# Two seams of a fused attention and two-layer kernel: the hand-over between the layers, and the last block with its stores

### What does this kernel compute?

```python
def _attn_ref(q, k, v):              # (8, 8, 576, 64) each
    k_p = k.reshape(B, H, Sp, pool, D).mean(axis=3)       # pool = 8
    v_p = v.reshape(B, H, Sp, pool, D).mean(axis=3)
    scores = scale * np.matmul(q, k_p.transpose(0, 1, 3, 2))
    ...                              # softmax over the pooled keys
    return np.matmul(attn, v_p)

def _moe_ref(x, w_in, w_out):        # (4608, 512), (512, 2048), (2048, 512)
    h = x @ w_in
    g = np.where(h > 0.0, h, np.exp(np.minimum(h, 0.0)) - 1.0)
    return g @ w_out

def _moe2_ref(x, w_in, w_out, a, b):
    h = x @ w_in
    h2 = h * h
    P = a[0] + a[1] * h + a[2] * h2 + a[3] * h2 * h
    Q = 1.0 + np.abs(b[0]) * np.abs(h) + np.abs(b[1]) * h2
    return (P / (Q + 1e-06)) @ w_out

def reference(...):                  # heads joined into 512 columns between the first two
    return _moe2_ref(_moe_ref(_attn_ref(q, k, v)...)...)
```

### Which lines change?

- In the last unit of the first layer, ACT does `x2_evict` ahead of the logarithm and the exponential of the second block of layer two; before, it did it after them.
- The last block (`f` = 15) of the last tile is worked as two halves of 256 tokens, numbered LAST and LAST + 1 and in two different `hid` banks. Its down part takes token groups 0 and 1 first, with all three products, and then 2 and 3; each group signals its end by itself.
- The last four banks are copied by ACT (0 and 2) and DVE (1 and 3); ACT issues the stores of 0 and 2 from its own queue, SP those of 1 and 3.

In the hunks left out, the operations on `q_b`, `p_b`, `r_b`, `g_b`, `gb_hi` and `gb_lo` take the columns `part(t)` and the bank `hid_b(t, f)`, and POOL splits one more half.

```diff
...
@@ -274,6 +276,18 @@
     def step_no(b, half, f):
         return b * 32 + (16 * half + f)
+
+    NS = NTB * NF
+    LAST = NS - 1
+
+    def part(t):
+
+        if isinstance(t, int) and t >= LAST:
+            return slice((t - LAST) * (TB // 2), (t - LAST + 1) * (TB // 2))
+        return slice(0, TB)
+
+    def hid_b(t, f):
+        return hid[(f + (3 if isinstance(t, int) and t > LAST else 2)) % 4]
     block = nc.Block()
     with block:
@@ -439,8 +453,9 @@
                 tile(jj * 2, 0)
                 tile(jj * 2 + 1, 1)
             tile(NTB - 1, 0)
-            for i in range(4):
-                store_out(NTB - 1, i)
+            for n, i in enumerate((1, 3)):
+                sp.wait_ge(out_last, n + 1)
+                sp.dma_start(out_rows[4 * (NTB - 1) + i], out_sb[:, i, :]).then_inc(out_out[i], 16)
             for i in range(4):
                 sp.wait_ge(out_out[i], 16 * NTB)
@@ -581,6 +596,34 @@
                     last = mm(acc[i][:], gb_lo[f // 2 % 2][:, f % 2, i * P:(i + 1) * P], w_hi[:, f, DM:],
                               start=False, stop=(f == NF - 1))
                 last.then_inc(acc_b, 1)
+
+            def up_b_last(par):
+
+                f = NF - 1
+                for t in (LAST, LAST + 1):
+                    pe.wait_ge(m_done, t - 3)
+                    cs = part(t)
+                    n = 0
+                    for c in range(KT):
+                        for w, x in ((w_hi, xb_hi), (w_lo, xb_hi), (w_hi, xb_lo)):
+                            last = mm(hid_b(t, f)[:, cs], w[:, f, c * P:(c + 1) * P], x[par][:, c, cs],
+                                      start=(n == 0), stop=(n == 3 * KT - 1))
+                            n += 1
+                    last.then_inc(hb_psum, 1)
+
+            def down_b_last():
+
+                f = NF - 1
+                for h in range(2):
+                    pe.wait_ge(gb_hi_done, LAST + h + 1)
+                    for i in (2 * h, 2 * h + 1):
+                        g = gb_hi[f // 2 % 2][:, f % 2, i * P:(i + 1) * P]
+                        mm(acc[i][:], g, w_hi[:, f, DM:], start=False, stop=False)
+                        mm(acc[i][:], g, w_lo[:, f, DM:], start=False, stop=False)
+                    pe.wait_ge(gb_lo_done, LAST + h + 1)
+                    for i in (2 * h, 2 * h + 1):
+                        mm(acc[i][:], gb_lo[f // 2 % 2][:, f % 2, i * P:(i + 1) * P], w_hi[:, f, DM:],
+                           start=False, stop=True).then_inc(acc_last, 1)
             def unit(b, half):
                 known = isinstance(b, int)
@@ -638,11 +681,16 @@
                 known = isinstance(j, int)
                 first, last = known and j == 0, known and j == NTB - 1
                 for f in range(NF):
-                    if f + LAGB < NF:
+                    if last and f + LAGB == NF - 1:
+                        up_b_last(par)
+                    elif f + LAGB < NF:
                         up_b(j, par, f + LAGB, j * NF + (f + LAGB), first=first)
                     elif not last:
                         up_b(j + 1, 1 - par, f + LAGB - NF, j * NF + (f + LAGB))
-                    down_b(j, f, j * NF + f, first=first)
+                    if last and f == NF - 1:
+                        down_b_last()
+                    else:
+                        down_b(j, f, j * NF + f, first=first)
             tile(0, 0)
             tile(1, 1)
...
@@ -771,10 +823,9 @@
                         read_b(f + ELAG - NF, f + ELAG - NF)
                         if f == NF - 1:
                             gb_split_hi(0, 0)
+                            x2_evict(PAIRS, 0)
                         seed_ln(f + ELAG - NF, f + ELAG - NF)
                         seed_exp(f + ELAG - NF, f + ELAG - NF)
-                        if f == NF - 1:
-                            x2_evict(PAIRS, 0)
                     else:
                         exponent(t, f)
                     if not last:
@@ -843,15 +894,22 @@
                 first, last = known and j == 0, known and j == NTB - 1
                 for f in range(NF):
                     t = j * NF + (f + ELAG)
-                    if not (last and f >= NF - ELAG):
-                        read_b(t, f + ELAG)
-                    if not (last and f > NF - ELAG):
-                        gb_split_hi(t - 1, f + ELAG - 1)
+                    if last and f == NF - 1 - ELAG:
+                        read_b(LAST, NF - 1)
+                        gb_split_hi(LAST - 1, NF - 2)
+                        read_b(LAST + 1, NF - 1)
+                        for n in (LAST, LAST + 1):
+                            seed_ln(n, NF - 1)
+                            seed_exp(n, NF - 1)
+                        for n in (LAST, LAST + 1):
+                            gb_split_hi(n, NF - 1)
+                        break
+                    read_b(t, f + ELAG)
+                    gb_split_hi(t - 1, f + ELAG - 1)
                     if f == 0 and not first:
                         out_evict(j - 1)
-                    if not (last and f >= NF - ELAG):
-                        seed_ln(t, f + ELAG)
-                        seed_exp(t, f + ELAG)
+                    seed_ln(t, f + ELAG)
+                    seed_exp(t, f + ELAG)
                     if first and f < WREST:
                         split_w_hi(2 * NF - WREST + f)
                     if not last and f in X_STEPS:
@@ -867,7 +925,12 @@
                 tile(jj * 2, 0, jj)
                 tile(jj * 2 + 1, 1, jj)
             tile(NTB - 1, 0)
-            out_evict(NTB - 1)
+            for n, i in enumerate((0, 2)):
+                act.wait_ge(acc_last, i + 1)
+                act.wait_ge(out_out[i], 16 * (NTB - 1))
+                nc.scalar.mul(out_sb[:, i, :], acc[i][:], -1.0).then_inc(out_done, 1)
+                act.wait_ge(out_done, 4 * (NTB - 1) + n + 1)
+                act.dma_start(out_rows[4 * (NTB - 1) + i], out_sb[:, i, :]).then_inc(out_out[i], 16)
         @block.vector
...
@@ -1128,8 +1194,14 @@
             def tile(j):
                 known = isinstance(j, int)
                 for f in range(NF):
-                    if not (known and j == NTB - 1 and f >= NF - ELAG):
-                        slot_b(j * NF + (f + ELAG), f + ELAG)
+                    if known and j == NTB - 1 and f == NF - 1 - ELAG:
+                        for n in (LAST, LAST + 1):
+                            denominator(n, NF - 1)
+                            powers(n, NF - 1)
+                        for n in (LAST, LAST + 1):
+                            rational(n, NF - 1)
+                        break
+                    slot_b(j * NF + (f + ELAG), f + ELAG)
                     if known and j == 0 and 1 <= f <= WREST:
                         split_w_lo(2 * NF - WREST + f - 1)
@@ -1139,6 +1211,10 @@
                 tile(jj * 2)
                 tile(jj * 2 + 1)
             tile(NTB - 1)
+            for i in (1, 3):
+                dve.wait_ge(acc_last, i + 1)
+                dve.wait_ge(out_out[i], 16 * (NTB - 1))
+                nc.vector.tensor_scalar(out_sb[:, i, :], acc[i][:], -1.0, None, ALU.mult).then_inc(out_last, 1)
         @block.gpsimd
...
```

More of the change, by code:

```diff
@@ L259, in build @@
     acc_b = sem("acc_b")
+    acc_last = sem("acc_last")
+    out_last = sem("out_last")
     out_done = sem("out_done")
@@ L730, in read_b @@
                 if not isinstance(t, int) or t >= 2:
[L731 to L735, removed]
+                    act.wait_ge(gb_done, LAST - 1 if isinstance(t, int) and t > LAST else t - 1)
+                cs = part(t)
+                h = hid_b(t, f)[:, cs]
+                nc.scalar.activation(q_b[:, f % 2, cs], h, ACT.Square)
+                nc.scalar.activation(r_b[:, f % 2, cs], h, ACT.Abs, scale=coef[:, 4:5]).then_inc(den_in, 1)
+                nc.scalar.activation(p_b[:, f % 2, cs], h, ACT.Identity, bias=coef[:, 2:3],
                                      scale=coef[:, 3:4]).then_inc(hb_read, 1)
@@ L740, in seed_ln @@
                 act.wait_ge(q_done, t + 1)
-                nc.scalar.activation(r_b[:, f % 2, :], q_b[:, f % 2, :], ACT.Ln, bias=ln_bias[:],
+                cs = part(t)
+                nc.scalar.activation(r_b[:, f % 2, cs], q_b[:, f % 2, cs], ACT.Ln, bias=ln_bias[:],
                                      scale=LN_SCALE).then_inc(ln_done, 1)
@@ L747, in seed_exp @@
                 act.wait_ge(p3_done, t + 1)
-                nc.scalar.activation(hid[(f + 2) % 4][:], r_b[:, f % 2, :], ACT.Exp, bias=exp_bias[:],
+                cs = part(t)
+                nc.scalar.activation(hid_b(t, f)[:, cs], r_b[:, f % 2, cs], ACT.Exp, bias=exp_bias[:],
                                      scale=-1.0).then_inc(seed_done, 1)
@@ L754, in gb_split_hi @@
                     act.wait_ge(acc_b, t - 3)
-                nc.scalar.copy(gb_hi[f // 2 % 2][:, f % 2, :], g_b[:, f % 2, :]).then_inc(gb_hi_done, 1)
+                cs = part(t)
```

(21 more changed lines are left out.)

### What does the profiler show before the change?

How to read it: one execution, slowest core, us unless ns; L and a number is a source line. 1 busy time by engine, 2 the same in 40 slices (tenths; PEclk the granted TensorE clock), 3 DMA queues, 4 the chain that set the end, 5 groups by cost and what they waited for, 6 DMA issues and landing times. The chain is left out here.

```text
span 1760.3 us, 30248 instructions
## 1 busy us (share of the span) xinstructions
PE 1730.1 (98%) x10400; PEld 1573.3 (89%) x10400; DVE 1254.2 (71%) x2209; ACT 940.3 (53%) x1752; POOL 533.0 (30%) x529
## 2 busy tenths in 40 slices
PE   6899999999999999999999999999999999999998
PEld 5899999999999999999998878888888888888887
DVE  6876776667766677567646878777777777777775
ACT  3434333333333333333346777676767676767675
POOL 2333333333233333233323333232322222222222
PEclk8999999999999999999999999999999999999999
DMA  8432432323323333243234000000101010101000
GB/s 221 123 78 65 90 79 68 86 62 91 72 66 89 71 83 78 57 98 65 55 115 152 1 18 31 22 27 13 36 2 47 0 48 1 48 0 48 0 25 24
DMA packets 269605, 103.75 MB, mean 59 GB/s; under 512 B 221344, under 2 KB 245920, under 8 KB 269472
## 3 DMA queue, kind: packets, MB, share of 16 engines
q1 hardware_dynamic: 269472, 102.09, 22.2%
HBM read 69.90 MB, written 32.15 MB: 58 GB/s over the span
## 5 line engine op out<-in xcount | busy, mean ns | idle before, releaser
L1183 POOL TENSOR_TENSOR ga_lo<-g_a,ga_hi 128x288 fp32r<-128x288 f32 x256 | 214.7, 839 | 605.5 <-ACT ga_hi L712 605.5
L1192 POOL TENSOR_TENSOR gb_lo<-g_b,gb_hi 128x512 fp32r<-128x512 f32 x144 | 189.4, 1315 | 533.6 <-ACT gb_hi L755 533.6
L527 PE MATMUL hid<-xa_hi,w_hi 128*128 128x288 f32 x1024 | 307.6, 300 | 6.0 <-DVE w_lo L878 4.9
L527 PE MATMUL hid<-xa_hi,w_lo 128*128 128x288 f32 x1024 | 302.3, 295 | 0.0
L527 PE MATMUL hid<-xa_lo,w_hi 128*128 128x288 f32 x1024 | 301.9, 295 | 0.0
L706 ACT ACTIVATE e_a<-e_a 128x288 f32<-128x288 f32 x256 | 113.6, 444 | 323.8 <-DVE e_a L986 323.1
L540 PE MATMUL acc<-ga_hi,w_hi 128*128 128x288 f32 x1024 | 280.1, 295 | 0.0
L541 PE MATMUL acc<-ga_hi,w_lo 128*128 128x288 f32 x1024 | 279.9, 295 | 0.0
L577 PE MATMUL acc<-w_hi,gb_hi 128*128 128x512 f32 x576 | 228.3, 396 | 3.7 <-ACT x_sb L720 2.5
L562 PE MATMUL hid<-xb_hi,w_hi 128*128 128x512 f32 x576 | 227.7, 395 | 0.0
L578 PE MATMUL acc<-w_lo,gb_hi 128*128 128x512 f32 x576 | 227.2, 394 | 0.0
(11 more groups left out here) (122 smaller groups left out, 3337.7 us busy)
## 6 DMA issues: line engine op xcount, KB each, us to landing
p_t<-prob_t SPq DMA_DIRECT2D x135, 96.0 KB, 2.1
pt_lo<-p_t SPq DMA_DIRECT2D x45, 288.0 KB, 2.8
x_t<-x_sb SPq DMA_DIRECT2D x64, 144.0 KB, 2.0
xb_lo<-x_t SPq DMA_DIRECT2D x9, 1024.0 KB, 5.0
out<-out_sb SPq DMA_DIRECT2D x36, 256.0 KB, 2.0
q_raw<-in_q SPq DMA_DIRECT2D x240, 36.0 KB, 1.9
kv_raw<-in_k SPq DMA_DIRECT2D x32, 256.0 KB, 3.9
kv_raw<-in_v SPq DMA_DIRECT2D x64, 128.0 KB, 3.5
```

The source lines that it names most:

```text
L527: last = mm(hid[f % 2][:, 0:UN], w[:, f, c * P:(c + 1) * P], x[half][:, c, :], start=(n == 0), stop=(n == 3 * KT - 1))
L1183: nc.gpsimd.tensor_tensor(ga_lo[:, f % 2, :], g_a[:, f % 2, :], ga_hi[:, f % 2, :].bitcast(F32), ALU.subtract).then_inc(ga_lo_done, 1)
L1192: nc.gpsimd.tensor_tensor(gb_lo[f // 2 % 2][:, f % 2, :], g_b[:, f % 2, :], gb_hi[f // 2 % 2][:, f % 2, :].bitcast(F32), ALU.subtract).the ...
```

### How long did it take before?

| what | value |
|---|---|
| time, median of 3 runs (lowest to highest) | 1765.02 us (1764.67 to 1765.37) |
| the profiled execution: its own time, its span | 1762.04 us, 1760.3 us |
| PE busy | 1730.1 us, 98% |
| DVE busy | 1254.2 us, 71% |
| ACT busy | 940.3 us, 53% |
| POOL busy | 533.0 us, 30% |
| DMA | 103.75 MB, mean 59 GB/s |
| matmul up, second layer (L562, 128x512) | 1728 matmuls, 393 to 395 ns each |

### Faster or slower?

The edit hardly moved the run time (-0.18%).

The changed kernel takes 1763.20 us (median of 15 executions, 1759.03 to 1764.17), the kernel before 1765.24 us (15 executions, 1764.67 to 1766.26). Between the medians that is 2.0 us, or 0.12%. The measured ratio, 0.9982 with a 95% interval of 0.9974 to 0.9990, follows the means (1762.05 us and 1765.30 us): 3.2 us, or 0.18%. The two differ because the times of the changed kernel fall in two groups.

What follows compares the result with a forecast made beforehand. TensorE was taken to bound the kernel almost everywhere (98% busy). 1765.0 us less 0.3 at the seam and 1.4 at the end gave 1763.3 us, range 1761.4 to 1764.6.

Steps and rivals of the forecast that it cites:

- 0.3 us at the seam of the layers: From the first to the second layer: of about 4 us TensorE gets ahead, only the ACT/DVE chain's own 0.3 us stays.
- 1.4 us at the end: After the last block: two banks finished early, the other two copied side by side, last store issued about 1.4 us earlier.
- The halves' cost: Last block of the last tile: its half-width matmuls cost about 0.1 us, by allowance; net gain there 1.3 to 1.5 us.
- The half clock behind the seam: Behind TensorE's 2.50 us idle time at the seam: granted clock 0.50, estimated to cost another 1.4 us.
- the 4 us: TensorE's lead from the seam, about 4 us, nearly all lost again inside the same tile; if it survived, 1759.5 us.
- The feared way to slower: New pauses at blocks 7 and 8 drop the clock, late second half stalls TensorE at the end: 1766 us; slower, chance 0.03.

### Why was the prediction right?

The forecast was 1763.3 us, 1761.4 to 1764.6, with no change beyond 0.2% as the likeliest; the kernel measured 1763.20 us against 1765.24 us. Its sum, 0.3 us at the seam of the layers and 1.4 us at the end, is what executions of like matmul pace show: the slower cluster of the changed kernel has a median of 1763.57 us, 1.67 us below the kernel before.

That the median met the forecast to 0.1 us is luck in part. The forecast knew nothing of two clusters. 7 of the 15 times, from 1759.03 to 1760.95, lie below its whole range, and 1763.20 us is the lowest of the other 8; with one more time in the faster cluster the median would have been 1760.95 us, outside the range. The two terms of the sum are what was right.

- **Main cause: the end of the kernel.** With the last block worked in halves and the copies and stores shared out, and the seam as before, the kernel took 1764.10 us against 1765.66 us, 1.56 us less; 1.4 us was forecast. From the end of TensorE's last matmul to the end of the span passed 5.1 us before and 3.6 us after, since the stores start that much earlier.
- **How the end gains.** The forecast said that the last store is issued 1.4 us earlier and that half of the stored data has left by then. Issuing ended 2.55 us behind TensorE's end before (1757.71) and 1.09 us behind it after (1759.32), 1.46 us earlier. About 43% had left by then, but about 38% before as well (338 and 363 GB/s in the windows after, 111 and 406 GB/s before), so that this share is hardly a difference between the two. The data leave in one stretch of about 2.7 us at full DMA in both kernels; in the changed one it began at about 1758.1, as TensorE ended at 1758.23, and before some 1.5 us behind TensorE's end. It could begin earlier because bank 0 was finished and its copy begun 1.59 us ahead of TensorE's end; before, the copies began 0.04 us behind it. In the kernel before, DMA was already full from the first store on, so copying banks side by side or a second queue would by themselves hardly have moved the end; that is argued from the windows, and neither was tried alone.
- **The halves' cost was right.** The 24 narrow matmuls up took from 1744.04 to 1746.92, 2.88 us, against 2.79 us for twelve wide ones: 0.09 us more, where the forecast allowed 0.1. TensorE did not wait in the last block.
- **The seam: the pause goes, the gain does not stay.** The pause of 2.50 us was removed, and TensorE then waited 1.50 us at block 7 and 1.61 us at block 8 for casts of the ACT/DVE chain, which had moved by only 0.3 us, as the forecast said. Tile 1 began 0.31 us earlier; with the seam alone changed it was 0.25 us, against 0.3 us forecast. That the chain takes the gain back was shown by making it lighter: with five VectorE operations left out, the same move brought tile 1 forward by 3.87 us, the pause and a half clock together.
- **The half clock behind the seam** was read as a cost of 1.4 us. The profiled execution did pay it (4.23 us for a group of 12 matmuls that otherwise takes 2.80 us), but lost nothing by it at tile 1: an execution with the same 2.50 us pause and no half clock reached tile 1 after 97.58 us, one with it after 97.59 us, and ACT's copies set tile 1 in both. The forecast lost nothing by this reading, since it let nearly all of the 4 us be taken back. The Trainium skill (TensorE: Matmul & The Clock Gate, Part 1) says that the watcher which lowers the clock runs free of the kernel. The traces fit that: the same 2.50 us pause met 0.50 in two executions and 1.00 in a third.
- **The feared way to slower did not come:** the profiled execution kept its clock at 1.00 through the two new pauses of 1.50 and 1.61 us. What a half clock there would cost, no run shows.
- **Not foreseen: two paces.** In the second layer a block takes 5.566 us in some executions and 5.594 us in others, which moves the whole time by about 3 us, more than the change itself. The faster cluster held 7 of 15 executions of the changed kernel, 3 of 11 with the seam alone, 1 of 11 with the end alone, and none of 15, 2 of 29 and 3 of 15 of the kernel before in three sets. The difference between the medians, 2.0 us in place of 1.7 us, contains some of that, and the 3.2 us between the means contain about 1.5 us of it. What picks the pace is open. A half-clock stretch does not decide it: with pauses of 4.0 and 5.7 us put in, the clock fell to 0.50 and the pace behind it stayed at 5.59 us. Whether the change itself makes the faster pace more frequent is not settled by these counts: 7 of 15 against none of 15 speak for it, but with the old seam and the five VectorE operations left out it was 4 of 10.

### What carries over to other kernels?

Before you count a removed pause as a gain, follow the engines that feed the waiting one: where they run their own chain without waiting for it, what stays is how far the chain moves. The next hand-overs say where the rest is returned: here one had 0.3 us of slack, and at another TensorE already waited 1.24 us. At a kernel's end, count from the first store to the end: when the last stores fill the DMA (406 and 412 GB/s here), finishing part of the output early is what shortens the tail. When single executions fall in clusters, compare within a cluster and compare distances inside the traces; two profiled spans can point the wrong way, as they did here.

### What was not expected of the hardware?

- Wide matmuls have two paces at the same granted clock of 1.00: 5.566 / 24 = 231.9 ns and 5.594 / 24 = 233.1 ns from start to start at 512 columns. Ahead of the seam, where both layers' blocks alternate, all eight profiled executions step 4.37 to 4.38 us from one up block of the second layer to the next; the two that later ran at 5.566 us a block had a half-clock stretch right behind a seam pause of 2.50 us, but such a stretch was not enough elsewhere. Nor is the pace drawn once for an execution: in all eight the first two blocks up of the second layer take 2.55 us from the first start to the twelfth, and the last one ahead of the seam takes 2.57 to 2.58; behind the seam two executions go on at 2.55 and six at 2.57.
- Narrow ones are 120 ns apart at 256 columns (2.88 us for 24) and 133 ns at 288 (955.40 - 954.34 over eight, in the trace before). The Trainium skill (TensorE: Matmul & The Clock Gate, Back-to-back issue gap) gives the columns over 2.4 GHz and about 2.5 ns for an isolated matmul, 215.8 ns for 512 columns as an estimate from it, and about 131 ns for 512 columns in a stream of weight loads and matmuls. The stream here, float32 matmuls with rounded operands and a weight load each, agrees with neither: it takes 16 to 17 ns more than the first, and the measurement decides.
- The last 1.05 MB, issued from one queue before and from two after, left in about 2.7 us of full DMA in both; the second queue brought no higher rate (363 GB/s over the full microsecond in the middle, where the one queue reached 406 and 412).
